# First batch's pooled values summed by accumulating transfers, and two weight pieces' low parts made on GpSimd

**Profile.** The page is one execution under the profiler, slowest core; times in us unless marked ns, Lnnn a source line. Parts: engine busy times, 40 slices in busy tenths (PEclk is TensorE's granted clock), DMA queues, the critical chain, the costliest instruction groups (busy, mean ns, idle before and its releaser), DMA issues.

```text
span 972.6 us, 20170 instructions
## 1 busy us (share of the span) xinstructions
PE 964.2 (99%) x7916; PEld 912.4 (94%) x7917; DVE 604.1 (62%) x1364; ACT 385.2 (40%) x1027; POOL 163.0 (17%) x210
## 2 busy tenths in 40 slices
PE   8999999999999999999999999999999999999998
PEld 5989999999999999999999999999999999999998
DVE  7687656566555566555348884634749946667552
ACT  5576544335334434434325623232324521322221
POOL 7304420004000000000006930000008910000000
PEclk9799999999999999999999999999999999999999
DMA  9534531116111211110132301112023132120202
GB/s 248 181 122 97 115 56 55 27 49 129 27 29 36 75 45 37 60 28 17 36 128 81 104 14 43 54 45 66 1 87 114 64 107 88 44 87 23 88 10 78
DMA packets 55661, 67.88 MB, mean 70 GB/s; under 512 B 6760, under 2 KB 37832, under 8 KB 55568
## 3 DMA queue, kind: packets, MB, share of 16 engines
q1 hardware_dynamic: 48112, 62.67, 20.6%
q0 software_dynamic: 6816, 3.55, 2.7%
q10 hardware_dynamic: 640, 0.39, 0.2%
HBM read 52.42 MB, written 14.16 MB: 68 GB/s over the span
## 4 chain that ended last, share of the span: by engine, by line
PE 94%; ACT 3%; DVE 2%; DMA 1%; issue 0%; ACTq 0%; DVEq 0%
PE bank L572 29%; PE bank L573 28%; PE bank L574 28%; PE bank L536 2%; PE bank L500 2%; PE bank L521 2%; PE bank L558 1%; PE bank L512 1%; ACT weights L1104 1%; DMA q_sb<-qT 1%; PE bank L546 1%; ACT prob L1060 1%; PE bank L487 0%; DVE g_sb L818 0%; ACT g_sb L1093 0%
## 5 line engine op out<-in xcount | busy, mean ns | idle before, releaser
L574 PE MATMUL bank<-x_hl,gv_hl 128*128 128x256 f32 x768 | 217.8, 284 | 0.0
L573 PE MATMUL bank<-x_hl,gv_hl 128*128 128x256 f32 x768 | 217.8, 284 | 0.0
L572 PE MATMUL bank<-x_hl,gv_hl 128*128 128x256 f32 x768 | 217.7, 283 | 0.0
L572 PE MATMUL bank<-x_hl,weights 128*128 128x384 f32 (+1 forms) x448 | 149.1, 333 | 1.5 <-DVE weights L793 1.4
L573 PEld LDWEIGHTS bank<-x_hl,gv_hl 128*128 128x128 f32 x768 | 147.6, 192 | 0.9
L572 PEld LDWEIGHTS bank<-x_hl,gv_hl 128*128 128x128 f32 x768 | 147.6, 192 | 0.9
L572 PE MATMUL bank<-g_hl,weights 128*128 128x384 f32 (+1 forms) x448 | 147.8, 330 | 0.0
L574 PEld LDWEIGHTS bank<-x_hl,gv_hl 128*128 128x128 f32 x768 | 147.6, 192 | 0.0
L1314 POOL TENSOR_TENSOR gv_hl<-gv_raw,gv_hl 128x256 fp32r<-128x256 f32 x84 | 72.5, 898 | 447.9 <-ACT gv_hl L1110 447.9
L573 PE MATMUL bank<-x_hl,weights 128*128 128x384 f32 (+1 forms) x448 | 145.2, 324 | 0.0
L574 PE MATMUL bank<-x_hl,weights 128*128 128x384 f32 (+1 forms) x448 | 145.0, 324 | 0.0
(11 more groups left out here) (127 smaller groups left out, 1605.7 us busy)
## 6 DMA issues: line engine op xcount, KB each, us to landing
landing<-w SPq DMA_DIRECT2D x32, 256.0 KB, 4.7
x_raw<-yT_scratch SPq DMA_DIRECT2D x14, 512.0 KB, 4.4
v_win<-v_windows SPq DMA_DIRECT2D x46, 105.0 KB
q_sb<-qT SPq DMA_DIRECT2D x88, 48.0 KB, 2.3
partT_scratch<-out_sb SPq DMA_DIRECT2D x16, 256.0 KB, 2.2
out_sb<-partT_scratch SPq DMA_DIRECT2D x4, 1024.0 KB, 5.1
outT<-out_sb SPq DMA_DIRECT2D x16, 256.0 KB, 2.0
k_sb<-kT SPq DMA_DIRECT2D x14, 288.0 KB, 3.5
```

Source lines behind the costliest of these rows:

```text
L572: nc.tensor.matmul(out, w_hi, x_hi, start=first, stop=False)
L573: nc.tensor.matmul(out, w_hi, x_lo, start=False, stop=False)
L574: return nc.tensor.matmul(out, w_lo, x_hi, start=False, stop=last)
```

**Starting point.**

- median of 3 runs: 973.19 us
- lowest: 972.29 us
- the profiled execution's own time: 974.45 us
- span in the trace: 972.6 us
- PE (TensorE) busy: 964.2 us, 99%
- DVE (VectorE) busy: 604.1 us, 62%
- ACT (ScalarE) busy: 385.2 us, 40%
- POOL (GpSimd) busy: 163.0 us, 17%
- one 128x256 low part on GpSimd (L1314): 898 ns
- one 128x512 low part on VectorE (L793), 14 to 42 us: 800 ns
- granted TensorE clock, 20 to 25 us, 25 to 30 us, 35 to 40 us: 0.95, 0.50, 1.00
- DMA engines' busy share, 10 to 25 us: 0.97 to 1.03
- longest wait of TensorE for another engine's work: 1.2 us

**Computes.**

```python
v_d = v.reshape(B, H, Sd, factor, D).mean(axis=3)      # factor = 4, Sd = 144
out_d = sm_attn(q_d, k_d, v_d)                          # 144 pooled queries and keys
out_up = np.repeat(out_d, factor, axis=2)
out_local = np.matmul(attn, v)                          # band of |i - j| < 4
x = (out_up + out_local)                                # then, by token:
h = x @ w_in;  g = elu(h);  y = g @ w_out               # first layer, 512 -> 2048 -> 512
out = (silu(y @ w_gate) * (y @ w_val)) @ w_out2         # second layer, 512 -> 1536 -> 512
```

**Change tried.** For batch 0, the first two of each four token rows are loaded for all pairs at once into `v_half`, and four transfers issued by GpSimd add the other two rows onto them. TensorE sums the two remaining rows by product for pair 0 alone; for pairs 1, 2 and 3 GpSimd adds the two rows first and TensorE uses the sum. After these three sums GpSimd makes the low parts of the second and third weight pieces (in the order of loading), which VectorE made before; then it sums pair 0 for the later units. The query load of unit 2 moves from ScalarE's queue to SyncE's, the transposes of unit 1 go before the outputs of unit 0, and ScalarE makes the high part of the second piece earlier.

```diff
-ORDER_V = [1, 0, 2, 3]
-SUMMED_BY_PRODUCT = (0, 2, 3)
+LOWS_BY_POOL = (1, 2)
+ORDER_V = [1, 2, 3, 0]
+SUMMED_BY_PRODUCT = (0,)
...
-        v_raw = first("v_raw", [PK, PAIRS, TILES, POOL, P], F32)
+        v_half = first("v_half", [PK, PAIRS, TILES, 2, P], F32)
...
+        def wait_low(eng, i):
+            if i in LOWS_BY_POOL:
+                eng.wait_ge(pool_low_done, 2 * (LOWS_BY_POOL.index(i) + 1))
+            else:
+                eng.wait_ge(w_lo_done, i + 1 - sum(k < i for k in LOWS_BY_POOL))
...
-                pe.wait_ge(v_raw_loaded[p], 64)
+                pe.wait_ge(v_half_added, 64)
                 for c in range(TILES):
-                    for r in range(POOL):
+                    for r in range(2):
                         for half in range(2):
...
+            pe_transposes(pe, 1)
             pe_outputs(pe, 0)
-            pe_transposes(pe, 1)
             pe_transposes(pe, 2)
...
             dve_weight_low(dve, 0)
             dve_x_low(dve, 1)
-            dve_weight_low(dve, 1)
             dve_output(dve, 2)
             dve_x_low(dve, 2)
-            dve_weight_low(dve, 2)
...
+            act_weight_a(act, 1)
             act_copies(act, 3)
             act_x_high(act, 1)
-            act_weight_a(act, 1)
...
+        def pool_add_halves(pool):
+            pool.wait_ge(v_half_loaded, 64)
+            for c in range(TILES):
+                for to, h, rows in pooled_rows(c):
+                    pool.dma_start(v_half[to, :, c, :, :], v_rows[0, :, rows, h, 2:POOL, :].rearrange("p k r d -> k p r d"),
+                                   accum_op=ALU.add).then_inc(v_half_added, 16)
+
         def pool_pool_v(pool, i):
             p = ORDER_V[i]
-            pool.wait_ge(v_raw_loaded[p], 64)
-            if p in SUMMED_BY_PRODUCT:
-                pool.wait_ge(outputs_done, p + 1)
-            x = v_raw[:, p, :, :, :]
-            for c in range(TILES):
-                for h in range(2):
-                    cols = slice(DH * h, DH * h + DH)
-                    nc.gpsimd.tensor_tensor(x[:, c, 0:2, cols], x[:, c, 0:2, cols], x[:, c, 2:4, cols], ALU.add).then_inc(v_half_sums, 1)
-            pool.wait_ge(zero_rows_set, 3)
-            pool.wait_ge(v_half_sums, 2 * TILES * (i + 1))
+            if i == 0:
+                pool.wait_ge(v_half_added, 64)
+                pool.wait_ge(zero_rows_set, 3)
+            x = v_half[:, p, :, :, :]
             for c in range(TILES):
                 add = nc.gpsimd.tensor_tensor(v_pool[0:PK, 0, p, c, :], x[:, c, 0, :], x[:, c, 1, :], ALU.add)
             add.then_inc(v_pooled, 1)
+
+        def pool_weight_low(pool, i):
+            n = ORDER_A[i]
+            pool.wait_ge(w_hi_done, i + 1)
+            for at in range(0, PIECE, BLOCK):
+                cols = slice(at, at + BLOCK)
+                nc.gpsimd.tensor_tensor(piece(n, 1)[:, cols], raw(n)[:, cols], piece(n, 0)[:, cols].bitcast(F32),
+                                        ALU.subtract).then_inc(pool_low_done, 1)
...
-            for i in range(PAIRS):
+            pool_add_halves(pool)
+            for i in range(PAIRS - 1):
                 pool_pool_v(pool, i)
+            for i in LOWS_BY_POOL:
+                pool_weight_low(pool, i)
+            pool_pool_v(pool, PAIRS - 1)
...
+            load_q(sp, 2)
+            load_halves(sp)
             load_vwin(sp, 0)
-            load_vraw(sp, 0)
             load_vwin(sp, 1)
-            load_vraw(sp, 1)
             load_vwin(sp, 2)
-            load_vraw(sp, 2)
             load_piece_a(sp, 0)
             load_vwin(sp, 3)
-            load_vraw(sp, 3)
```

More of the change, by code:

```diff
@@ L350, in build @@
         vwin_first_loaded = [sem(f"vwin_first_loaded{j}") for j in range(2)]
-        v_raw_loaded = [sem(f"v_raw_loaded{p}") for p in range(PAIRS)]
-        v_half_sums, v_pooled, v_rows_added = sem("v_half_sums"), sem("v_pooled"), sem("v_rows_added")
+        v_half_loaded, v_half_added = sem("v_half_loaded"), sem("v_half_added")
+        v_pooled, v_rows_added = sem("v_pooled"), sem("v_rows_added")
         piece_loaded = [sem(f"piece_loaded{j}") for j in range(LOADS)]
         w_hi_done, w_lo_done = sem("w_hi_done"), sem("w_lo_done")
+        pool_low_done = sem("pool_low_done")
         pool_step, ident_set, zero_rows_set = sem("pool_step"), sem("ident_set"), sem("zero_rows_set")
@@ L545, in pe_outputs @@
                             at = c * P + half * QT
-                            mm = nc.tensor.matmul(y[cols, GROUP:GROUP + PQ], v_raw[:, p, c, r, cols], pT[0:PK, at:at + PQ],
-                                                  start=(c == 0 and r == 0), stop=(c == TILES - 1 and r == POOL - 1))
+                            mm = nc.tensor.matmul(y[cols, GROUP:GROUP + PQ], v_half[:, p, c, r, cols], pT[0:PK, at:at + PQ],
+                                                  start=(c == 0 and r == 0), stop=(c == TILES - 1 and r == 1))
                 mm.then_inc(outputs_done, 1)
@@ L580, in pe_hidden @@
                 if t == 0:
-                    pe.wait_ge(w_lo_done, PLACE_A[2 * f] + 1)
+                    wait_low(pe, PLACE_A[2 * f])
                 wait(pe, g_done, s - 1)
@@ L595, in pe_accumulate @@
             if t == 0:
-                pe.wait_ge(w_lo_done, PLACE_A[2 * f + 1] + 1)
+                wait_low(pe, PLACE_A[2 * f + 1])
             pe.wait_ge(g_hi_done, s + 1)
@@ L1176, in _ @@
         def _(act):
-            for u in range(PROLOGUE):
-                load_q(act, u)
+            load_q(act, 0)
+            load_q(act, 1)
+            load_q(act, 3)
             act.wait_ge(pool_step, 5)
@@ L1367, in load_vwin, with load_halves @@
             sp.dma_start(vwin_home(u)[PK:CHUNK, :, :], v_windows[a, row, p, :, at:at + TILES, :]).then_inc(done, 16)
-        def load_vraw(sp, p):
+        def load_halves(sp):
             for c in range(TILES):
                 for to, h, rows in pooled_rows(c):
-                    sp.dma_start(v_raw[to, p, c, :, :], v_rows[0, p, rows, h, :, :]).then_inc(v_raw_loaded[p], 16)
+                    sp.dma_start(v_half[to, :, c, :, :],
+                                 v_rows[0, :, rows, h, 0:2, :].rearrange("p k r d -> k p r d")).then_inc(v_half_loaded, 16)
         def load_piece_a(sp, i):
             n = ORDER_A[i]
-            wait(sp, w_lo_done, i - LOADS + 1)
+            if i >= LOADS:
+                wait_low(sp, i - LOADS)
             if n >= ALIASED:
@@ L1379, in load_piece_a @@
                 sp.wait_ge(v_pooled, PAIRS)
+                sp.wait_ge(outputs_done, PROLOGUE)
             sp.dma_start(raw(n), w1[n // 2] if n % 2 == 0 else w2[n // 2]).then_inc(piece_loaded[i % LOADS], 16)
```

**Estimate beforehand.** TensorE bounds the end from about 80 us, before that a chain from the first weight product at 25.66 us; the removed 4 us are lost in the wait, about 2 us come on top: 975 us, range 970.5 to 979.5 us.

**Effect.** Slower: a run takes 0.94% more time than it did.

The kernel went from 972.29 us to 980.66 us (medians of five runs each). The ratio is 1.0094, with a 95% interval of 1.0077 to 1.0110: slower, by 7.5 to 10.7 us. It is formed from the single runs, without the one of before that was disturbed and took 2401.41 us, so it is not quite the quotient of the medians. The profiled executions stand at 974.45 us before and 981.04 us after, with spans of 972.6 us and 979.2 us.

What follows compares the result with a forecast made beforehand.

Steps and rivals of the forecast that it cites:

- the strongest way to a slower one: Before the first weight product, accumulating packets queue behind window and weight loads until 27 us, all passing on: 981 us.
- What bounds the start: Chain from the first weight product at 25.66 us: moving that start moves the end by about as much.
- The new wait: Ahead of TensorE's sums, ready at 16.89 us: four accumulating transfers take 9 to 10 us, landing at about 22 us.
- The addition itself: Accumulating in GpSimd's four transfers: no term of its own, within 8.4 us read from four half-size accumulating transfers.
- From the landing to the first weight product: GpSimd adds three pairs, 1.41 to 2.12 us each; the weight product starts near 27.5 us instead of 25.66 us.
- What the change removes: Product sums of pairs 0, 2 and 3 on TensorE before the first weight product: about 4 us less work.
- The low parts on GpSimd: Two subtractions of some 0.9 us each end just before needed; VectorE gains 1.7 us that no one waits for.

**Why the prediction was wrong.**

The prediction was 975.0 us with a range of 970.5 to 979.5 us; the kernel took 980.66 us. This is the time of the case that the prediction named as the strongest way to a slower one, 981 us: the accumulating packets queue behind the window and weight loads until 27 us (by its own sum, 5 us later than 22 us, that makes 980 us). The mechanism is akin, but the match of the number is in part luck. The transfers shared the engines with the loads instead of coming behind them all, they landed at 25.72 us and not at 27 us, and the half clock afterwards, which that case did not have, added about 2 us.

**The main cause.** The kernel is slower because TensorE waits 8.6 us for the four accumulating transfers, which share full DMA engines with loads that are needed only later. Without these transfers (two of each four token rows are then left out) the kernel took 969.63 us, with them 980.66 us; with the sync engine's later loads, weight pieces above all, held back until the transfers had landed it took 974.89 us.

**What bounds the start: right.** It said that whatever moves the first weight product moves the end by about as much. From the third ELU (the activation of the first layer; 35.09 us before, 41.77 us after) to the end it took 937.5 us before and 937.4 us after, and 937.4 to 938.2 us in the six further kernels. The shift of 6.7 us at that point is the shift of 6.6 us in the span. The first weight product itself moved by 7.5 us (25.66 to 33.14 us).

**The new wait: the right mechanism, the wrong size.** The step that failed is the landing time of the four accumulating transfers. The prediction took 8.4 us, from the first issue to the last landing, off four such transfers in the middle of the kernel, made it 9 to 10 us for twice the bytes, a busy VectorE and full DMA engines together, and put the landing at 22 us. They landed at 25.72 us, 13.6 us after the first issue. The rows it leaned on came from a stretch with room: over 78 to 112 us the two queues together took 52% of the DMA engines (29.1% and 23.2%), while at 12 to 24 us the engines were full. They were so before the change too (0.97 to 1.03 over 10 to 25 us), and the prediction named the full DMA, but it allowed at most 1.6 us for that, the bytes and VectorE together. The sync engine's queue now also runs further ahead: it had issued ten weight pieces by 16.2 us, where before the change it took until 22.1 us. Its timeline in the changed kernel:

```profile
7.46 0.37 SPq L1405 DMA_DIRECT2D landing<-w  x1
...
8.32 1.33 SPq L1405 DMA_DIRECT2D landing<-w  x3
...
13.26 2.93 SPq L1405 DMA_DIRECT2D landing<-w  x6
```

With pieces 1 and later, and what follows them in that queue, held back until the transfers had landed, the last landing came 7.4 us after the first issue, at 20.15 us, and the kernel took 974.89 us. That is the forecast time of 975.0 us, though with the landing almost 2 us earlier than the 22 us assumed.

**How the loads slow the transfers.** They do not wait behind all of the loads, they share the engines with them. The view of the queues in stretches of 2 us (packets, MB, share of 16 engines) has, for the changed kernel over 18 to 20 us,

```profile
q1 hardware_dynamic: 206, 0.37, 62.4%
q0 software_dynamic: 188, 0.16, 50.3%
```

and with those loads held back, over 16 to 18 us,

```profile
q0 software_dynamic: 273, 0.19, 73.3%
```

so in full flow the transfers move about 0.16 MB in 2 us beside the loads and 0.19 MB or a little more alone. More is lost at the start: by 18 us the changed kernel had passed 128 of the 704 packets, the one with held loads 478. The slow start is not the addition's: with plain copies among the loads 0.17 of 0.59 MB had passed by 18 us. The Trainium skill says in DMA: Bandwidth & Descriptors, under SWDGE vs HWDGE vs iDMA, that each DMA engine has internal queues, different ones for GpSimd's transfers and for the sync engine's, and round-robins between them. The trace agrees from 18 to 24 us, where 46 to 50% of the engines are listed for GpSimd's queue and 60 to 65% for the other; it gives no such half to GpSimd's queue in its first 4 us (7.0% over 14 to 16 us, 28.1% over 16 to 18 us), and the cause of that slow start is open.

**The addition itself: in the sum only at its price with room.** The 8.4 us were read from accumulating transfers, so they held the longer issue and the addition where the engines had room. Among the loads it costs more. With plain copies of the same bytes in place of the additions the kernel took 978.04 us instead of 980.66 us, and the last landing came 10.7 us after the first issue instead of 13.6 us. An added block of 0.59 MB went in 704 packets, a copied one in 224. With the later loads held back, copies took 973.17 us and additions 974.89 us, with overlapping intervals; in the traces the stretch from the first issue to the last landing is 1.4 us shorter with copies, which is what their issue saves on GpSimd, 2.60 us against 4.02 us.

**From the landing to the first weight product: the wrong path, and the clock left out.** The prediction put 5.5 us there, for GpSimd's sums of three pairs at 1.41 to 2.12 us each; it took 7.4 us (25.72 to 33.14 us). GpSimd was not what bound it: its three sums took 3.89 us in all and were done at 29.69 us, and the chain of waits from 25.77 to 33.14 us is TensorE's alone, at half clock. After TensorE had stood idle from 17.1 us on, its granted clock fell from 1.00 to 0.50 (of the two levels 2.4 and 1.2 GHz) near 20 us and stayed there until about 40 us; the 24 products of the first pair took 1.52 us of the chain where the same 24 take 0.83 us at full clock, in the kernel without the second transfers. Kept busy with 36 idle products during the wait, TensorE kept 1.00 in the profiled execution, the first weight product came 5.4 us after the landing, and the stretch from the first pooled products to the third ELU took 13.1 us instead of 16.0 us. That gain of 2.9 us did not show in the time, 981.05 us; of it 1.3 us went to transfers that landed later in the profiled execution, and where the rest went over the timed runs is open. With held loads, idle products shortened the stretch from 14.1 to 11.9 us and the kernel took 973.78 us against 974.89 us, with overlapping intervals. So the clock is a second, smaller part, shown in the traces and not clearly in the times.

**What the change removes: right as far as shown.** The prediction put the removed product sums at 4 us. On the chains of waits at full clock, 48 products took 1.53 us before, 24 take 0.83 us and 12 take 0.34 us, and the three sums of before took 5.26 us (the last of them partly at half clock), so about 3.8 us go, an estimate from these rows. In the kernel without the second transfers, the stretch from the first pooled products to the third ELU took 12.2 us instead of 18.2 us before the change, but with less time at the half clock (about 3.4 us instead of 10.2 us), so the sums account for part of these 6.0 us. In time that kernel took 969.63 us, 2.6 us less than the 972.22 us of before beside it; it also loads 0.59 MB less on full engines, so the gain of the removed sums alone is not shown.

**The low parts on GpSimd: right as far as shown.** The prediction had them end just before they are needed. No cost of them shows: the kernel with them and without the second transfers is faster than before, and TensorE's waits list nothing of GpSimd. They were not tested by themselves.

The sum, redone from the two profiles: the first pooled products start 8.88 us later (16.89 to 25.77 us), and from there to the third ELU it takes 2.2 us less (18.2 to 16.0 us), so 6.7 us in all. The medians differ by 8.4 us rather than 6.6 us because the profiled execution of before was one of the longer ones, 974.45 us at a mean granted clock of 0.995. In the 32 runs of before beside the further kernels, spans were 968.0 to 970.1 us at a mean clock of 1.000 and 970.1 to 973.8 us at 0.995 to 0.996.

**What to carry to other kernels.**

A transfer's duration is good only for the DMA load it was read under: before putting a transfer on the path, look at the DMA share of the stretch where it will land, and let the queue that runs ahead with loads for later wait until it has landed. An accumulating transfer saves compute work but adds a second transfer behind the first load, more packets, and an issue on GpSimd that starts only when GpSimd is free; here that cost 11 us, and the products it saved were worth about 4 us by the estimate above. When a wait makes TensorE idle, look at the granted clock after it too; here that was a second, smaller part.

**What the runs showed of the hardware.**

- An accumulating transfer costs GpSimd more to issue than a copy of the same shape. The tile views give min/median/max ns, for the changed kernel with its additions and then for the same kernel with plain copies of the same bytes:

```profile
L1293 POOL DMA_DIRECT2D v_half<-v_rows x4: 1097/1512/2064, 12.1 to 14.1; - x4
```

```profile
L1293 POOL DMA_DIRECT2D v_half<-v_rows x4: 628/643/782, 12.9 to 14.8; - x4
```

- It also moved the same 0.59 MB in about three times as many packets, 704 against 224.
- With the sync engine's later loads out of the way, that longer issue was all that the additions cost in the two traces: from the end of the issue to the last landing it took 3.3 us with additions and 3.4 us with copies. Among those loads it was 9.6 us and 8.1 us.
- The granted clock fell to 0.50 not only after an idle stretch of TensorE, as in the changed kernel, but also in the kernel before, near 25 us, while TensorE was listed as busy all the time with products of 48 to 128 columns (5.00 of 5.00 us over 20 to 25 us, mean clock 0.95, then 0.50 over 25 to 30 us).
- The moment when the first key and query rows have landed varied by 1.8 us between executions of nearly the same code (GpSimd's first key sum started at 9.25 us in one and 11.05 us in another), which is as large as some of the effects looked for here.
